# One tile of 128 tokens at a time through the dense layer, and the next scores issued ahead of the weighted values

### What does this kernel compute?

```python
def _attn_ref(q, k, v):
    scores = scale * np.matmul(q, k.transpose(0, 1, 3, 2))
    kth = np.partition(scores, -top_k, axis=-1)[..., -top_k:-top_k + 1]     # top_k = 32
    scores = np.where(scores >= kth, scores, -1000000000.0)
    scores = scores - np.max(scores, axis=-1, keepdims=True)
    attn = np.exp(scores)
    attn = attn / (np.sum(attn, axis=-1, keepdims=True) + 1e-09)
    return np.matmul(attn, v)

def _moe_ref(x, w_in, w_out):          # the dense layer, 512 -> 2048 -> 512
    h = x @ w_in
    return (h * np.cos(h)) @ w_out

def _moe2_ref(x, w_gate, w_output_gate, w1, w2):      # 8 experts, 512 -> 1024 -> 512
    logits = x @ w_gate
    e_idx = np.argmax(logits, axis=1)
    # probs = softmax(logits), gate_w = probs of the chosen expert
    eom = 1.0 / (1.0 + np.exp(-(x @ w_output_gate)))
    for e in range(E):
        mask = e_idx == e
        h = np.maximum(x[mask] @ w1[e], 0.0)
        out[mask] = gate_w[mask, None] * eom[mask, e, None] * (h @ w2[e])
    return out
```

### What does the change do?

Every tile, the last two too, now goes through the same ten steps: four steps with a quarter of the first product each (four groups of 128 columns in one bank), four with a quarter of the second product, one for the transpose and one for the gates. Tile t enters at step 4t + 7, so that the first products of one tile run in the same steps as the second products of the tile before. TensorE issues the scores of the next step before the weighted values of the current one, and ScalarE copies them before it copies the attention output. Sine and Abs now come once a tile for each half, on 1024 elements a partition; VectorE does both parts of the range reduction together ahead of a step's passes. The loop goes on for ten steps after tile 17 enters, and the code for the last two tiles is gone; the early routing of VectorE and the early counts of TensorE are placed near its end, and both pairs of routing exponentials stand behind ScalarE's whole loop.

```diff
-BLOCK = 2
-FULL = NT // BLOCK - 1
-BT = BLOCK * P
-H_PER = 4
-LOOP = NS + LAG
-
-LAST = (NT - 2, NT - 1)
-LATE_BANK = (3, 3, 1, 2, 3, 1, 2, 3)
+FQ = NF // 4
+HF = NF // 2
+ENTER = 4 + LAG
+LOOP = 4 * (NT - 1) + ENTER + 10
...
+def dense_at(s):
+
+    return [(t, s - (4 * t + ENTER)) for t in range(NT) if 0 <= s - (4 * t + ENTER) < 10]
+
+
+def tile_at(s, i):
+    return next((t for t, at in dense_at(s) if at == i), None)
...
-            def gate(st, piece):
-
-                for m, i in block_at(st):
-                    if i in (3, 5):
-                        g = (i - 3) // 2
-                        f = g * 8 + piece * 2
-                        pool.wait_ge(s["cos_done"], m * 8 + 4 * g + 2 + piece // 2 + 1)
-                        nc.gpsimd.tensor_tensor(HS[:, f:f + 2, :], HS[:, f:f + 2, :], R[:, g, piece * 2:piece * 2 + 2, :],
-                                                ALU.mult).then_inc(s["gated_done"], 1)
+            def product(t, g):
+                for piece in range(2):
+                    f = g * HF + piece * FQ
+                    pool.wait_ge(s["cos_done"], 4 * t + 2 * g + 2)
+                    hs = HS[:, t % 2, f:f + FQ, :]
+                    nc.gpsimd.tensor_tensor(hs, hs, R[:, g, piece * FQ:(piece + 1) * FQ, :], ALU.mult).then_inc(s["gated_done"], 1)
...
-                for piece in range(4):
-                    gate(st, piece)
-
-            for t in LAST:
-                for f in range(0, NF, 4):
-                    pool.wait_ge(s["cos_done"], FULL * 8 + (t - LAST[0]) * 4 + f // 8 * 2 + 2)
-                    hs = HS[:, f:f + 4, t % 2 * P:t % 2 * P + P]
-                    nc.gpsimd.tensor_tensor(hs, hs, R16[:, f:f + 4, :], ALU.mult).then_inc(s["gated_done"], 1)
+                for i in (3, 5):
+                    if tile_at(st, i) is not None:
+                        product(tile_at(st, i), (i - 3) // 2)
...
-            def copy_h(m, f):
-                act.wait_ge(s["dense_filled"], m * MOE_FILLS + f + 1)
-                copy(HS[:, f, :], HO[:, f % 2, 0:BT]).then_inc(s["dense_emptied"], 1)
+                    copy(XT[:, m, sp_.p, :], bank[:, 0:P]).then_inc(s["small_emptied"], 1)
+
+            def copy_h(t, q):
+                act.wait_ge(s["hidden_filled"], 4 * t + q + 1)
+                copy(HS[:, t % 2, q * FQ:(q + 1) * FQ, :].rearrange("p a n -> p (a n)"), HO[:, 0, :]).then_inc(s["hidden_copied"], 1)
...
             act.wait_ge(s["const_ready"], 3)
+            copy_scores(0)
             for st in range(LOOP):
                 u = st - LAG
-                dense = block_at(st)
-                if st < NS:
-                    copy_scores(st)
                 if 0 <= st - 2 < NS:
                     exps(st - 2, 0)
                     exps(st - 2, 1)
-                for m, i in dense:
-                    if i < 4:
-                        copy_h(m, 4 * i)
-                        copy_h(m, 4 * i + 1)
                 if 0 <= st - 1 < NS:
                     below(st - 1, 0)
                     below(st - 1, 1)
+                for t, i in dense_at(st):
+                    if i < 4:
+                        copy_h(t, i)
                 if 0 <= u < NS:
                     copy_probs(u)
-                for m, i in dense:
+                for t, i in dense_at(st):
                     if i in (3, 5):
-                        for h in range(2):
-                            sine(m, (i - 3) // 2, h)
-                    if i < 4:
-                        copy_h(m, 4 * i + 2)
+                        sine(t, (i - 3) // 2)
                     if i in (2, 4):
-                        absolute(m, (i - 2) // 2, 0)
-                    if i < 4:
-                        copy_h(m, 4 * i + 3)
-                    if i in (2, 4):
-                        absolute(m, (i - 2) // 2, 1)
-                    if i in (6, 7):
-                        copy_y(2 * m + i - 6)
+                        absolute(t, (i - 2) // 2)
+                if st + 1 < NS:
+                    copy_scores(st + 1)
                 if 0 <= u < NS:
                     copy_x(u)
-                for m, i in dense:
+                for t, i in dense_at(st):
+                    if i == 7:
+                        copy_y(t)
                     if i == 8:
-                        copy_logits(2 * m)
-                        copy_yT(2 * m + 1)
+                        copy_yT(t)
                     if i == 9:
-                        copy_logits(2 * m + 1)
-                    if i == 7:
-                        copy_yT(2 * m)
-                if st >= LOOP - 2:
-                    late_copy(LAST[0], st - (LOOP - 2))
-
-            late_copy(16, 2)
-            copy_logits(14)
-            copy_yT(15)
-            late_copy(16, 3)
-            late_cosines(16, 0)
-            copy_logits(15)
-            late_copy(17, 0)
-            late_cosines(16, 1)
-            late_copy(17, 1)
-            late_copy(17, 2)
-            late_cosines(17, 0)
-            late_copy(17, 3)
-            late_cosines(17, 1)
+                        copy_logits(t)
             route_exps(1, slice(0, EARLY))
-            copy_y(16)
-            copy_yT(16)
-            copy_y(17)
-            copy_logits(16)
-            copy_yT(17)
-            copy_logits(17)
             route_exps(2, slice(EARLY, NT))
...
+            def fold(t, g):
+                hs = HS[:, t % 2, g * HF:(g + 1) * HF, :].rearrange("p a n -> p (a n)")
+                r = R[:, g, :, :].rearrange("p a n -> p (a n)")
+                dve.wait_ge(s["hidden_copied"], 4 * t + 2 * g + 2)
+                at_least(dve, s["gated_done"], 4 * (t - 1) + 2 * g + 2)
+                V.tensor_scalar(r.bitcast(I32), hs, 1.0 / TWO_PI, None, ALU.mult).then_inc(s["reduced_done"], 1)
+                dve.wait_ge(s["reduced_done"], 4 * t + 2 * g + 1)
+                V.scalar_tensor_tensor(out=r, in0=r.bitcast(I32), scalar=-TWO_PI, in1=hs,
+                                       op0=ALU.mult, op1=ALU.add).then_inc(s["reduced_done"], 1)
...
+            def folds(st):
+                for i in (2, 4):
+                    if tile_at(st, i) is not None:
+                        fold(tile_at(st, i), (i - 2) // 2)
+
+            EARLY_AT = 4 * (NT - 1) + ENTER + 2
+            for st in range(EARLY_AT + 1):
+                folds(st)
+                attention(st)
...
-            late_reduce(16, 0)
-            late_reduce(16, 1)
             dve.wait_ge(s["small_emptied"], SMALL["g", EARLY - 1] + 1)
             choose(early)
-            late_reduce(17, 0)
-            late_reduce(17, 1)
+            for st in range(EARLY_AT + 1, LOOP):
+                folds(st)
             weigh(early, 1)
...
-            def hidden(m, f):
-                at_least(pe, s["dense_emptied"], m * MOE_FILLS + f - 1)
-                if f == 0:
-                    pe.wait_ge(s["small_emptied"], SMALL["o", 8 * m + 7] + 1)
-                    if m == 0:
+            def hidden(t, q):
+                if q == 0:
+                    pe.wait_ge(s["small_emptied"], SMALL["o", 4 * t + 3] + 1)
+                    if t == 0:
                         pe.wait_ge(s["ld_win"], 16)
-                for kd in range(KD):
-                    last = MM(HO[:, f % 2, 0:BT], win[:, kd, f * P:(f + 1) * P], XT[:, m % 2, kd, :], start=kd == 0, stop=kd == KD - 1)
-                last.then_inc(s["dense_filled"], 1)
-
-            def outputs(m, t, f0):
-                if f0 == 0:
-                    pe.wait_ge(s["dense_emptied"], m * MOE_FILLS + NF - 1 + t)
-                    if m == 0 and t == 0:
+                at_least(pe, s["hidden_copied"], 4 * t + q)
+                for j in range(FQ):
+                    f = q * FQ + j
+                    for kd in range(KD):
+                        last = MM(HO[:, 0, j * P:(j + 1) * P], win[:, kd, f * P:(f + 1) * P], XT[:, t % 2, kd, :], start=kd == 0, stop=kd == KD - 1)
+                last.then_inc(s["hidden_filled"], 1)
+
+            def outputs(t, q):
+                if q == 0:
+                    at_least(pe, s["y_copied"], t)
+                    if t == 0:
                         pe.wait_ge(s["ld_wout"], 16)
-                for f in range(f0, f0 + 4):
-                    if f % 2 == 0:
-                        pe.wait_ge(s["gated_done"], 8 * m + f // 2 + 1)
-                    last = MM(HO[:, t, :], HS[:, f, t * P:(t + 1) * P], wout[:, f, :], start=f == 0, stop=f == NF - 1)
-                if f0 == NF - 4:
-                    last.then_inc(s["dense_filled"], 1)
-
-            def dense(st, part):
-                for m, i in block_at(st):
-                    if i < 4:
-                        hidden(m, 4 * i + 2 * part)
-                        hidden(m, 4 * i + 2 * part + 1)
-                    elif i < 8:
-                        outputs(m, i % 2, 8 * (i // 6) + 4 * part)
+                pe.wait_ge(s["gated_done"], 4 * t + q + 1)
+                for f in range(q * FQ, (q + 1) * FQ):
```

(182 more changed lines are left out.)

24 lines of the change are left out of this document (1 added, 23 removed).

### Where does the old version spend its time?

How to read it: one execution, slowest core, us unless ns; L and a number is a source line. 1 busy time by engine, 2 the same in 40 slices (tenths; PEclk the granted TensorE clock), 3 DMA queues, 4 the chain that set the end, 5 groups by cost and what they waited for, 6 DMA issues and landing times. The chain is left out here.

```text
span 1308.9 us, 17489 instructions
## 1 busy us (share of the span) xinstructions
PE 1211.9 (93%) x5746; PEld 776.0 (59%) x5747; DVE 843.3 (64%) x1690; ACT 620.6 (47%) x1032; POOL 556.2 (42%) x622
## 2 busy tenths in 40 slices
PE   2658999999999999999999998994999999999996
PEld 1436758758668578587686585772444444444443
DVE  7999998898999999989989997062111111111110
ACT  3455775776776857757757767240011111111110
POOL 2444664664654846646636557036111111111120
PEclk9977999999999999999999999997899999999998
DMA  9000011000011000010100000030441534340000
GB/s 354 13 9 17 10 49 40 26 9 17 19 38 49 19 25 18 9 37 21 57 17 10 17 1 1 17 135 19 157 154 36 182 135 156 136 163 32 23 6 0
DMA packets 31625, 73.02 MB, mean 56 GB/s; under 512 B 5658, under 2 KB 5658, under 8 KB 31040
## 3 DMA queue, kind: packets, MB, share of 16 engines
q1 hardware_dynamic: 25984, 62.43, 13.5%
q0 software_dynamic: 5568, 9.65, 2.3%
HBM read 64.55 MB, written 11.45 MB: 58 GB/s over the span
## 5 line engine op out<-in xcount | busy, mean ns | idle before, releaser
L667 DVE MAX8 tops<-scores_left 128x8 f32<-128x576 f32 x432 | 304.3, 745 | 0.0
L367 POOL TENSOR_TENSOR probs<-scores,probs 128x576 f32<-128x576 f32 x144 | 217.0, 1530 | 65.4 <-ACT probs L478 64.9
L921 PE MATMUL dense_banks<-weights,h_T 128*128 128x512 f32 x512 | 234.8, 602 | 10.4 <-POOL h_T L387 10.4
L910 PE MATMUL dense_banks<-x_T,weights 128*128 128x256 f32 x1024 | 234.9, 382 | 0.0
L669 DVE MATCH_REPLACE8 scores_left<-tops,scores_left 128x576 f32<-128x576 f32 x288 | 211.4, 740 | 0.0
L910 PEld LDWEIGHTS dense_banks<-x_T,weights 128*128 128x128 f32 x1024 | 190.1, 190 | 34.8 <-issue 11.1
L1038 PE MATMUL score_banks<-weights,x_gathered_T 128*128 x400 | 183.0, 601 | 1.0 <-DVE x_gathered_T L815 1.0
L1057 PE MATMUL dense_banks<-weights,expert_h_T 128*128 x400 | 183.8, 592 | 0.0
L921 PEld LDWEIGHTS dense_banks<-weights,h_T 128*128 128x128 f32 x512 | 93.0, 191 | 114.4 <-issue 95.1
L820 DVE COPY expert_h_T<-dense_banks 128x512 f32<-128x512 f32 x25 | 17.3, 692 | 186.3 <-PE dense_banks L1048 186.3
L667 DVE MAX8 tops<-scores 128x8 f32<-128x576 f32 x144 | 101.4, 745 | 46.0 <-ACT scores L492 45.9
(11 more groups left out here) (149 smaller groups left out, 1439.2 us busy)
## 6 DMA issues: line engine op xcount, KB each, us to landing
weights<-in_moe_w SPq DMA_DIRECT2D x16, 2048.0 KB, 10.9
k_T<-in_k_T SPq DMA_DIRECT2D x16, 320.0 KB, 3.2
v_rows<-in_v_blocks SPq DMA_DIRECT2D x16, 320.0 KB, 3.4
y_rows<-y_rows_sb SPq DMA_DIRECT2D x18, 256.0 KB, 2.0
q_T<-in_q_tiles SPq DMA_DIRECT2D x16, 256.0 KB, 3.0
weights<-in_moe_w_in SPq DMA_DIRECT2D x1, 4096.0 KB, 17.2
weights<-in_moe_w_out SPq DMA_DIRECT2D x1, 4096.0 KB, 24.6
q_T_blocks<-in_q_mixed SPq DMA_DIRECT2D x2, 512.0 KB, 3.9
```

What stands on the lines that cost most here:

```text
L367: nc.gpsimd.tensor_tensor(ex, SS[:, u % 3, i, :], ex, ALU.subtract).then_inc(s["masked_done"], 1)
L667: V.max(top, src).then_inc(s["tops_done"], 1)
L910: last = MM(HO[:, f % 2, 0:BT], win[:, kd, f * P:(f + 1) * P], XT[:, m % 2, kd, :], start=kd == 0, stop=kd == KD - 1)
L921: last = MM(HO[:, t, :], HS[:, f, t * P:(t + 1) * P], wout[:, f, :], start=f == 0, stop=f == NF - 1)
```

### How long did it take before?

| what | before |
|---|---|
| measured, median of 3 | 1310.39 us |
| the profiled execution: its own time, and its span | 1311.28 us, 1308.9 us |
| TensorE busy, 0 to 40 / 40 to 70 / 70 to 130 us | 11.31 / 19.65 / 44.45 us |
| granted TensorE clock, 70 to 130 / 870 to 920 us | 0.72 / 0.81 (elsewhere 0.92 to 1.00) |
| 200 to 400 us: TensorE, VectorE, ScalarE, GpSimd busy | 196.70, 185.07, 138.88, 109.68 us |
| 400 to 600 us: the same | 196.31, 191.10, 140.30, 117.67 us |
| 870 to 920 us: the same | 31.60, 15.20, 7.01, 25.55 us |
| 1000 to 1309 us: TensorE | 298.08 us |
| VectorE's wait for copied scores, 200 to 600 us | 23.8 us |

### What was expected?

The prediction took TensorE to bound the steady stage, VectorE close behind. Last logits 22 us earlier against 23 us added on the routing chain gave +1 us, no change: 1311 us, range 1297 to 1324 us.

### Did it help?

The kernel now needs 1.2% more time.

The kernel took 1326.43 us (median of four runs, 1325.15 to 1327.88) beside 1310.78 us before, now also from four runs: the ratio is 1.0117, with a 95% interval of 1.0103 to 1.0131. That is 15.6 us slower, and outside the range of the forecast. The profiled execution spans 1325.6 us against 1308.9.

A forecast was written before the change was run, and what follows sets the result against it.

The forecast's parts named there:

- The chain: Routing path from last logits through exponentials and 18 table writes to first slot row: 34 us against 11, 23 us added.
- what was set against it: Last gate logits, copied at 898.8 us before, were to come 22 us earlier, against the 23 us added.
- the steady stretch: Some 68 steady steps of the attention, TensorE the limit: net 5 to 6 us saved at the attention's end.
- The width of the first products: Dense layer's first product in 128 columns instead of 256: 0.116 us a record against half of 0.114, about 3 us cost.
- The waits given back: TensorE's 6.0 us per 400 idle before the second product, ended by GpSimd: most given back, some 9 us saved.
- the half tile: Half a tile's products of 29.3 us, done by the attention's end: 15 us leaves the stretch after it.
- The waits there: Waits in the stretch after attention: perhaps 2 us leaves with the half tile's work.
- The limit: TensorE bounds the steady steps where the change acts, with VectorE close behind, so the steps can't shorten much.
- The balance: Whole kernel: -22 us at the last logits + 23 us on the routing chain = +1 us, no change, 1311 us.
- The strongest slower case of the forecast: Table loads and one bank of hidden values stall TensorE, steady stage gives nothing, routing chain paid whole: 1321 us.

### Why was the prediction wrong?

**What made the kernel slower.** The main cause is the place of the first two routing exponentials on ScalarE, behind the copy of the last logits. VectorE's early routing waits for them, and GpSimd's table writes wait for that, 18 of them at 1.27 us each. In the kernel before, 14 of the 18 had started, under TensorE's last products, by the time the last logits were copied (the first at 880.9 us); after the change the first started at 900.3 us, 7.3 us behind the last logits, and the expert stage began 17.4 us later. Moved back alone in the kernel before, these exponentials took it from 1310.3 to 1332.9 us. Moved forward alone in the changed kernel, they took it from 1326.4 to 1314.2 us, and two steps earlier to 1310.5 us, no slower than before.

**The chain was foreseen and rightly sized.** The forecast put 34 us from the last logits to the first slot row, against 11 before, 23 us added. It measured 34.3 and 11.0, 23.3 us added. By the Trainium skill ("ScalarE: Activation LUTs", What ACT_TABLE_LOAD costs) a table load takes about 1283 ns; the trace agrees, with 1.28 us for the one that this chain now holds. The page adds a drain of about 1380 ns to each switch of table; that doesn't show here, where the load started at 893.19 us, right behind the copy of the logits, and the exponential at 894.48 us.

**The step that failed is what was set against it.** The last logits were to come 22 us earlier: 5 to 6 us won in the steady stretch, 15 us because half a tile's dense work leaves the stretch behind the attention, and 2 us of waits there. They came 5.8 us earlier, at 893.0 instead of 898.8 us. Behind the attention the forecast was nearly right: from the copy of the last scores to that of the last logits it took 105.9 us before and 90.0 after, 15.9 less where 17 were booked. What failed is the steady stretch. The last scores were copied 10.1 us later (803.05 against 792.99), and VectorE's last pass ended 6.9 us later, where the attention was to end 5 to 6 us earlier. Two terms of that were wrong.

- *The width of the first products.* The forecast charged 3 us in all for 128 columns instead of 256. Put alone into the kernel before, the narrow matmuls moved the last logits by 7.2 us and the time by 6.3 us (1316.7 against 1310.4). The 3 us came from busy time divided by records. Busy time counts the fill of each run of records, which overlaps its neighbours: a run of 16 wide records is busy for 3.72 us, but the next work starts 3.56 us after it. With 128 columns the start-to-start time is 3.68 us. Start to start is the price on a full engine, and busy time hid more than half of the difference.
- *The waits given back.* The forecast booked 9 us for the 6.0 us per 400 that TensorE waited for GpSimd. They are indeed gone, but the new order has costs of its own on the same full engine. Coming from the scores, the values take 0.41 us to their second group of matmuls instead of 0.31, four times a tile. The second half of the dense layer's work in a step takes 3.53 us to the scores behind it, where it took 3.44 to the values. And the next tile's first product waits 0.36 us a tile for the copy of its input (the rows below). Start to start this comes to about 1.0 us a tile, an estimate from these rows, against 1.1 for the waits that went (2.2 us in one block of two tiles). So nothing of the 9 us was left. The steady pace is that of the narrow matmuls alone: 44.92 us a tile, where the kernel before with only the width changed took 44.97, and the kernel before 44.57. No run took these costs out of the changed kernel one by one, so their split stays a reading of the rows.

The first term makes some 4 us of the difference and the second 9. The remaining 2 to 3 us in the steady stretch stay open; the passes of two runs of nearly the same program ended 1.4 us apart. Of the terms behind the attention, the half tile is 14.0 us start to start and not 15. The waits there were rightly foreseen: TensorE's idle time between the last scores and the last logits fell from 4.5 to 2.3 us.

TensorE's timeline in the changed kernel: the entry into the values, and the wait for the copied input.

```profile
391.40 0.49 PE L802 MATMUL small_banks<-probs_T,v_rows 128*128 128x128 f32 x2
391.81 1.09 PE L805 MATMUL small_banks<-probs_T,v_rows 128*64 128x128 f32 x16
393.27 3.84 PE L818 MATMUL dense_banks<-x_T,weights 128*128 128x128 f32 x32 [0.36 <-ACT x_T L481]
```

**The limit was named rightly.** The forecast took TensorE for the limit of the steady stretch with VectorE close behind. VectorE looked like the culprit after the change, since it was busy 393.6 of 400 us between 200 and 600 us. But with its range reduction put back between the passes its work fell and the pace didn't move (44.92 us a tile, 1327.5 us in all). With a quarter of the first product left out, TensorE lighter and VectorE's program unchanged, the passes ended 45 us earlier: a tile took 42.5 us, and VectorE, busy for 399.35 of 400 us, was the limit.

**The balance.** Forecast -22 + 23 = +1 us. Measured -5.8 + 23.3, 17.4 us at the first slot row, 15.6 us in time; in the profiled executions the spans are 16.7 us apart, since the first slot's matmuls took 7.70 instead of 8.40 us in the changed kernel. The strongest slower case of the forecast, 1321 us, supposed that the steady stretch gives nothing. It didn't count that this stretch would get longer, by 7 us of width alone.

### What carries over to other kernels?

When a kernel's tail is folded into a loop, look at each engine's program order for small work that others hang on. Here two exponentials of half a microsecond decided when 18 table writes of 1.27 us could begin. Price a change of matmul width on a full engine from start to start in the timeline, never from busy time over records. And an engine almost without gaps need not be the limit: take work off each of the two and see which one moves the pace.

### What did the runs show of the hardware?

A `SCALAR_TENSOR_TENSOR` of VectorE over 1024 elements a partition took 2.17 us where it met GpSimd's product of the same kind of operands, and 1.21 to 1.23 us where it didn't. GpSimd's two multiplications beside it took 2.95 us instead of 2.49, and its tiny product of four elements right behind them took 1.18 instead of 0.20 us:

```profile
390.56 2.95 POOL L362 TENSOR_TENSOR h_T<-h_T,reduced_h 128x512 f32<-128x512 f32 x2 [1.62 <-ACT reduced_h L506]
...
392.42 2.17 DVE L602 SCALAR_TENSOR_TENSOR reduced_h<-reduced_h,h_T 128x1024 f32<-128x1024 int32 x1
...
393.47 1.18 POOL L337 TENSOR_TENSOR top_consts<-tops,top_factors 128x4 f32<-128x4 f32 x1
```

By the Trainium skill ("GPSIMD Engine Reference", Key points) GpSimd shares its SBUF interfaces with VectorE and contends with VectorE's instructions that have two SBUF inputs. The rows above agree. In them GpSimd's product came first. At 871.83 us in the same trace the `SCALAR_TENSOR_TENSOR` started 0.37 us ahead of the product; there it kept its 1.23 us, and the product took 3.22 us instead of 2.49. The contention cost the kernel nothing here: with VectorE's range reduction moved away from it the tile took the same 44.92 us.

A TensorE left idle for longer didn't make the next stage slower. It had a granted clock of 0.50, the lower of its two levels (1.2 GHz), while it waited from 900 us on in the changed kernel, for 28.70 us against 15.39 before, and the first slot's first twelve matmul records took 7.70 us against 8.40.
